# G from sums and differences of the weights' halves, and other slots for chunk 1's even parts

**Trace summary.** The page is one execution under the profiler, slowest core; times in us unless marked ns, Lnnn a source line. Parts: engine busy times, 40 slices in busy tenths (PEclk is TensorE's granted clock), DMA queues, the critical chain, the costliest instruction groups (busy, mean ns, idle before and its releaser), DMA issues.

```text
span 952.0 us, 11634 instructions
## 1 busy us (share of the span) xinstructions
PE 937.4 (98%) x4028; PEld 759.0 (80%) x4028; DVE 560.8 (59%) x835; ACT 584.6 (61%) x1004; POOL 650.2 (68%) x591
## 2 busy tenths in 40 slices
PE   7999989999999999999999999999999999999998
PEld 3578878888688888888788888888888888888886
DVE  5899899888398898897432442343334324333322
ACT  4576656767376676676566556556555555655554
POOL 4688879878298798778678557546645755665543
PEclk9999999999999999999999999999999999999999
DMA  8511100100310100200300200110020011001001
GB/s 282 180 61 42 44 1 1 44 25 0 75 58 23 54 23 12 98 1 1 118 14 1 87 1 1 43 44 1 1 87 1 0 44 44 1 1 44 0 1 44
DMA packets 25009, 38.19 MB, mean 40 GB/s; under 512 B 6537, under 2 KB 20233, under 8 KB 24196
## 3 DMA queue, kind: packets, MB, share of 16 engines
q1 hardware_dynamic: 24950, 37.44, 11.9%
HBM read 25.07 MB, written 12.35 MB: 39 GB/s over the span
## 4 chain that ended last, share of the span: by engine, by line
PE 86%; issue 0%; DVE 0%
PE PS L503 28%; PE PS L504 28%; PE PS L505 28%; PE PS L484 2%; DVE y L1002 0%; DVE eo L948 0%
## 5 line engine op out<-in xcount | busy, mean ns | idle before, releaser
L1323 POOL TENSOR_TENSOR g_lo<-h,g_hi 128x502 fp32r<-128x502 f32 x192 | 247.2, 1288 | 196.9 <-ACT g_hi L862 193.2
L1313 POOL TENSOR_TENSOR g_lo<-h,g_hi 128x502 fp32r<-128x502 f32 x192 | 251.1, 1331 | 79.5 <-ACT g_hi L829 78.8
L503 PE MATMUL PS<-g_lo,wo_hi 128*128 128x502 f32 x768 | 299.6, 390 | 1.4 <-issue 1.4
L504 PE MATMUL PS<-g_hi,wo_lo 128*128 128x502 f32 x768 | 298.9, 389 | 0.0
L505 PE MATMUL PS<-g_hi,wo_hi 128*128 128x502 f32 x768 | 297.6, 388 | 0.0
L824 ACT ACTIVATE PS<-h,slope 128x502 f32<-128x502 f32 x192 | 123.5, 675 | 81.1 <-DVE h L1053 81.0
L503 PEld LDWEIGHTS PS<-g_lo,wo_hi 128*128 128x128 f32 x768 | 144.6, 188 | 32.6 <-issue 2.1
L505 PEld LDWEIGHTS PS<-g_hi,wo_hi 128*128 128x128 f32 x768 | 144.6, 188 | 30.5
L504 PEld LDWEIGHTS PS<-g_hi,wo_lo 128*128 128x128 f32 x768 | 144.4, 188 | 29.3
L848 ACT ACTIVATE h<-h 128x502 f32<-128x502 f32 x144 | 89.2, 620 | 108.0 <-DVE h L1085 103.9
L862 ACT ACTIVATE g_hi<-h 128x502 fp32r<-128x502 f32 x192 | 119.9, 625 | 54.6 <-PE PS L505 45.5
(11 more groups left out here) (127 smaller groups left out, 1170.3 us busy)
## 6 DMA issues: line engine op xcount, KB each, us to landing
x_scratch<-y SPq DMA_DIRECT2D x12, 502.0 KB, 2.6
out_dram<-y SPq DMA_DIRECT2D x12, 502.0 KB, 3.4
xin<-xfold_dram SPq DMA_DIRECT2D x4, 1032.0 KB, 7.9
stage<-w_out_dram SPq DMA_DIRECT2D x16, 256.0 KB, 2.8
w_raw<-w_in_dram SPq DMA_DIRECT2D x8, 256.0 KB, 7.5
xin<-xfold_dram SPq DMA_DIRECT2D x2, 975.6 KB
trig_sb<-trig_dram SPq DMA_DIRECT2D x2, 754.0 KB, 14.3
x_even_raw<-x_scratch SPq DMA_DIRECT2D x3, 502.0 KB, 3.4
```

The lines of the kernel that those rows point to most:

```text
L503: nc.tensor.matmul(dst, a_hi, b_lo, start=first, stop=False, skip_group_check=more)
L504: nc.tensor.matmul(dst, a_lo, b_hi, start=False, stop=False, skip_group_check=more)
L1313: nc.gpsimd.tensor_tensor(g_lo[:, i, s, :], h[:, i, s, :], g_hi[:, i, s, :].bitcast(F32), ALU.subtract).then_inc(lo1_done, 1)
L1323: nc.gpsimd.tensor_tensor(g_lo[:, i, s, :], h[:, i, s, :], g_hi[:, i, s, :].bitcast(F32), ALU.subtract).then_inc(lo2_done, 1)
```

**Old kernel.**

| | us |
|---|---|
| median of 3 runs (lowest, highest) | 951.15 (950.83, 951.2) |
| the profiled execution's own time | 953.78 |
| its span in the profile | 952.0 |
| TensorE busy in the span | 937.4 (98%) |
| VectorE busy | 560.8 (59%) |
| ScalarE busy | 584.6 (61%) |
| GpSimd busy | 650.2 (68%) |

**Reference program.**

```python
X = np.fft.fft(x, axis=1)          # x: 2 x 3008 x 256
X = np.fft.fft(X, axis=2).real     # -> 6016 tokens of 256
h = X @ w_in                       # w_in: 256 x 2048
g = np.maximum(h, 0.0) + alpha * np.minimum(h, 0.0)
t = g @ w_out
h = t @ w_in2
g = h * (1.0 / (1.0 + np.exp(-h)))
return g @ w_out2
```

**Patch.** The cosine and sine matrices of size 256 have, at even frequencies, equal or opposite values in the two halves of the channels. So the two halves of `w_in` (128 rows each) are first added and subtracted (`w_sum`), by VectorE for pieces 0, 2 and 3 and by GpSimd for piece 1, and each piece takes two matmuls of 128 rows: the sum gives the even frequencies of both matrices, the difference the odd ones. The order of the channels in x follows (even ones first, then odd ones). ScalarE evacuates four half tiles for each piece and no longer makes a copy of the middle row (`G_row`); the middle column `g_mid` comes from a small transfer and one small matmul in place of 16 transfers. The factor `not_mid` goes from G to V's splits. The transforms wait for G's banks piece by piece, and those of V's even part for that part alone. In chunk 1 the even-part operations of VectorE stand in the slots 0, 1, 3, 4 and 7, 8, 10, 11, where they stood in 0 to 3 and 7 to 10.

```diff
+        w_sum = at("w_sum", WIDE, [F // PIECE, 2, PIECE], F32)
...
-            sp.dma_start(dm[:, 0], dmat[:, 0]).then_inc(dm_in[0], 16)
             load_w(0)
-            sp.dma_start(dm[:, 1], dmat[:, 1]).then_inc(dm_in[1], 16)
+            for r in range(2):
+                sp.dma_start(dm[:, r], dmat[:, r]).then_inc(dm_in[r], 16)
             load_x(0)
...
-            for n in range(F // PIECE):
-                sp.wait_ge(G_row_done, n + 1)
-                for t in range(n * PIECE // P, (n + 1) * PIECE // P):
-                    sp.dma_start(g_mid[:, t:t + 1], G_row[0:1, t * P:(t + 1) * P].rearrange("o (p n) -> o p n", n=1),
-                                 allow_slow_non_contiguous=True).then_inc(g_mid_in[n], 16)
+            sp.dma_start(eye_sb[0:FT, :], eye).then_inc(eye_in, 16)
             for q in range(4):
                 load_wo1(q)
+
+            sp.wait_ge(G_raw_done, F // PIECE)
+            for n in range(F // PIECE):
+                ts = slice(n * PIECE // P, (n + 1) * PIECE // P)
+                sp.dma_start(G_rows[ts, :], w_raw[0:1, n, 1, :].rearrange("o (t n) -> o t n", n=P)).then_inc(G_rows_in, 16)
...
-            def G_products():
-                for n in range(F // PIECE):
-                    for r in range(2):
-                        if n == 0:
-                            pe.wait_ge(dm_in[r], 16)
-                        for t in range(KT):
-                            if r == 0:
-                                pe.wait_ge(w_in[n][t], 16)
-                            last = nc.tensor.matmul(PS[:, (4 if r == 0 else 0) + n, :], dm[:, r, t, :], w_raw[:, n, t, :],
-                                                    start=(t == 0), stop=(t == KT - 1))
-                        last.then_inc(G_done, 1)
+            def G_product(n):
+                for r in range(2):
+                    if n == 0:
+                        pe.wait_ge(dm_in[r], 16)
+                    pe.wait_ge(w_sum_done[n], r + 1)
+                    nc.tensor.matmul(PS[:, 2 * n + r, :], dm[:, r, :], w_sum[:, n, r, :], start=True, stop=True).then_inc(G_done, 1)
...
+            pe.wait_ge(even_out[0], 1)
+            pe.wait_ge(eye_in, 16)
+            pe.wait_ge(G_rows_in, 16 * (F // PIECE))
+            nc.tensor.matmul(PS[:, 0, 0:FT], G_rows[0:FT, :], eye_sb[0:FT, :], start=True, stop=True).then_inc(g_mid_made, 1)
             pe.wait_ge(odd_out[0], 1)
...
             def G_evacuate(n):
+                half = P // 2
+                act.wait_ge(w_sum_done[n], 2)
+                act.wait_ge(G_done, 2 * n + 1)
+                nc.scalar.activation(w_raw[0:half, n, 1, :], PS[0:half, 2 * n, :], ACT.Copy)
+                nc.scalar.activation(w_raw[0:half, n, 0, :], PS[half:P, 2 * n, :], ACT.Copy)
                 act.wait_ge(G_done, 2 * n + 2)
-                nc.scalar.activation(w_raw[:, n, 0, :], PS[:, 4 + n, :], ACT.Copy).then_inc(G_raw_done, 1)
-                nc.scalar.activation(w_raw[:, n, 1, :], PS[:, n, :], ACT.Copy, scale=not_mid[:, 0:1]).then_inc(G_raw_done, 1)
-                nc.scalar.activation(G_row[0:1, n * PIECE:(n + 1) * PIECE], PS[0:1, n, :], ACT.Copy).then_inc(G_row_done, 1)
+                nc.scalar.activation(w_raw[half:P, n, 0, :], PS[0:half, 2 * n + 1, :], ACT.Copy)
+                nc.scalar.activation(w_raw[half:P, n, 1, :], PS[half:P, 2 * n + 1, :], ACT.Copy).then_inc(G_raw_done, 1)
...
+            def w_sums(n):
+                for t in range(KT):
+                    dve.wait_ge(w_in[n][t], 16)
+                nc.vector.tensor_tensor(w_sum[:, n, 0, :], w_raw[:, n, 0, :], w_raw[:, n, 1, :], ALU.add).then_inc(w_sum_done[n], 1)
+                nc.vector.tensor_tensor(w_sum[:, n, 1, :], w_raw[:, n, 0, :], w_raw[:, n, 1, :], ALU.subtract
+                                        ).then_inc(w_sum_done[n], 1)
...
-                if c == 1 and f < 4:
-                    eo_b(1, f)
-                if c == 1 and 7 <= f < 11:
-                    eo_b(2, f - 7)
+                if c == 1 and f in (0, 1, 3, 4):
+                    eo_b(1, (0, 1, 3, 4).index(f))
+                if c == 1 and f in (7, 8, 10, 11):
+                    eo_b(2, (7, 8, 10, 11).index(f))
...
+            w_sums(0)
             fold(0)
+            w_sums(2)
+            w_sums(3)
             fold(1)
             fold(2)
...
+            dve.wait_ge(g_mid_made, 1)
+            nc.vector.tensor_copy(g_mid[:, :], PS[:, 0, 0:FT]).then_inc(g_mid_out, 1)
             for c in range(CH):
                 phase1(c)
...
+            for t in range(KT):
+                pool.wait_ge(w_in[1][t], 16)
+            nc.gpsimd.tensor_tensor(w_sum[:, 1, 0, :], w_raw[:, 1, 0, :], w_raw[:, 1, 1, :], ALU.add).then_inc(w_sum_done[1], 1)
+            nc.gpsimd.tensor_tensor(w_sum[:, 1, 1, :], w_raw[:, 1, 0, :], w_raw[:, 1, 1, :], ALU.subtract).then_inc(w_sum_done[1], 1)
```

More of the change, by code:

```diff
@@ L56, in rows, with build @@
     return min(P, NP - j * P)
-def build(nc, xfold, trig, turn, dmat, mid_w, mid_fix, w_in1, w_out1, alpha, w_in2, w_out2, out):
+def build(nc, xfold, trig, turn, dmat, eye, mid_w, mid_fix, w_in1, w_out1, alpha, w_in2, w_out2, out):
     ctx = ExitStack()
@@ L89, in build @@
         a_sb = at("a_sb", o + 2 * PROD, [CW], F32)
-        G_row = at("G_row", o, [F], F32)
         o += 2 * PROD + 2048
@@ L99, in build @@
         y = at("y", o, [2, KT, CW], F32)
-        dm = at("dm", o, [2, KT, P], F32)
+        dm = at("dm", o, [2, P], F32)
         o += 2 * PROD
@@ L155, in build @@
         mid_diff = at("mid_diff", o + 1856, [ST], F32)
-        assert o + 1888 + SBUF0 <= SBUF_TOP
+        G_rows = at("G_rows", o + 1888, [P], F32)
+        eye_sb = at("eye_sb", o + 2400, [FT], F32)
+        assert o + 2464 + SBUF0 <= SBUF_TOP
         o = SBUF_TOP - SBUF0 - 2 * 4 * NPAIR * NA * P
@@ L187, in build @@
         stage_moved = [sem(f"stage_moved{j}") for j in range(4)]
-        g_mid_in = [sem(f"g_mid_in{n}") for n in range(F // PIECE)]
+        eye_in, G_rows_in, g_mid_made, g_mid_out = (sem(n) for n in ("eye_in", "G_rows_in", "g_mid_made", "g_mid_out"))
+        w_sum_done = [sem(f"w_sum_done{n}") for n in range(F // PIECE)]
         mid_stored, mid_in = sem("mid_stored"), sem("mid_in")
@@ L201, in build @@
         turned_u, turned_v, rot_u_done = sem("turned_u"), sem("turned_v"), sem("rot_u_done")
-        even_u_done, fold_v_done = sem("even_u_done"), sem("fold_v_done")
+        even_u_done, even_v_done, fold_v_done = sem("even_u_done"), sem("even_v_done"), sem("fold_v_done")
         eo_b_done, eo2_b_done, eo3_b_done = sem("eo_b_done"), sem("eo2_b_done"), sem("eo3_b_done")
@@ L211, in build @@
         even_out, odd_out, cos_out = [sem(f"even_out_{k}") for k in "UV"], [sem(f"odd_out_{k}") for k in "UV"], sem("cos_out")
-        G_done, G_raw_done, G_row_done = sem("G_done"), sem("G_raw_done"), sem("G_row_done")
+        G_done, G_raw_done = sem("G_done"), sem("G_raw_done")
         G_hi_done, G_lo_dve, G_lo_pool = sem("G_hi_done"), sem("G_lo_dve"), sem("G_lo_pool")
@@ L450, in _, with wait_folded @@
         def _(pe):
-            def G_products():
-                for n in range(F // PIECE):
-                    for r in range(2):
-                        if n == 0:
-                            pe.wait_ge(dm_in[r], 16)
-                        for t in range(KT):
-                            if r == 0:
-                                pe.wait_ge(w_in[n][t], 16)
-                            last = nc.tensor.matmul(PS[:, (4 if r == 0 else 0) + n, :], dm[:, r, t, :], w_raw[:, n, t, :],
-                                                    start=(t == 0), stop=(t == KT - 1))
-                        last.then_inc(G_done, 1)
+            def G_product(n):
[4 more added lines that the diff above has]
+                    nc.tensor.matmul(PS[:, 2 * n + r, :], dm[:, r, :], w_sum[:, n, r, :], start=True, stop=True).then_inc(G_done, 1)
             EVEN = (EVEN_0, EVEN_2)
             ODD = (ROT_C, ROT_S)
-            def wait_folded(b, j, q):
+            def wait_folded(b, j, q, even=False):
                 if b:
@@ L470, in wait_folded @@
                 elif q:
-                    pe.wait_ge(fold_v_done, j + 1)
+                    pe.wait_ge(even_v_done if even else fold_v_done, j + 1)
+                elif even:
+                    pe.wait_ge(even_u_done, j + 1)
                 else:
@@ L479, in transform @@
                 k = rows(j)
-                wait_folded(b, j, q)
+                wait_folded(b, j, q, parts == EVEN)
                 for n, what in enumerate(parts):
@@ L491, in mid_row @@
                 k = rows(j)
-                wait_folded(0, j, 0)
+                wait_folded(0, j, 0, True)
                 for n, (what, matrix) in enumerate(((EVEN_0, COS_4N), (EVEN_2, COS_2))):
@@ L538, in second_product @@
                 if c == 0 and f == 0:
-                    pe.wait_ge(even_out[0], 1)
+                    pe.wait_ge(g_mid_out, 1)
                     pe.wait_ge(odd_out[1], 1)
@@ L620, in phase2 @@
```

(65 more changed lines are left out.)

**Predicted.** TensorE was taken to bound the kernel nearly from end to end; 951.15 - 2.4 (waiting) - 0.3 (slow restart) + 0.3 (later front) = 948.75, say 948.7 us, range 946.0 to 951.3.

**Effect.** About level: a run takes 0.43% more time than it did.

The changed kernel takes 955.82 us (median of 5 runs, 955.26 to 956.64) against 951.15 us (950.82 to 951.2): 4.67 us slower, recorded ratio 1.0043 with a 95% interval of 1.003 to 1.0056. The profiled execution took 956.05 us; its span is 954.3 us, only 2.3 us over the 952.0 us before, because the profile before held a stall of its own near 120 us (the 4.30 us operation of the earlier trace rows).

A forecast was written before the change was run, and what follows sets the result against it.

The forecast's parts named there:

- The gain from the moved operations: Chunk 1's even-part operations on VectorE: their new slots save 2.4 us of TensorE waiting and 0.3 us of slow restart.
- about 0.3 us later: Ahead of chunk 0, VectorE's chain: four sums add 2.9 us, a lost wait saves 2.29 us, after a somewhat earlier fold(0).
- 2.9 us for the four sums: VectorE ahead of fold(1): four added sums, priced at 0.72 us each by the 128x516 operation.
- the rival that it named: VectorE sum at the front, or operation behind GpSimd's rotation, caught for another 3.6 us: 952.3 us; no separate chance given.
- 2.29 us wait: VectorE at the front: its wait for the third x tile goes, since sixteen small g_mid transfers leave the queue.
- somewhat earlier: VectorE at the front: fold(0) was to come somewhat earlier than before; no size given.
- The saving on TensorE: G's products at the front: 16 matmuls become 8, about 8 us less TensorE work, not booked because products wait for sums.
- the last product end near 20 to 21 us: G's last product on TensorE ends then, so the transforms, which began at 21.19 us, start about when they did.

**Why the prediction was wrong.**

The forecast was 948.7 us, faster; the kernel became 4.67 us slower. Two steps failed: a gain was booked that the median did not hold, and the front (all that comes ahead of chunk 0) was taken to be 0.3 us later, where it was 5.3 us later.

**The gain from the moved operations was not there to be had.** The prediction booked 2.4 us of waiting and 0.3 us of slow restart, because one even-part operation took 4.30 us in the profile before and TensorE waited 2.38 us behind it. But that profile's execution had itself taken 953.78 us, 2.63 us more than the median of 951.15, about the length of that stall. With the slots moved alone the kernel took 951.56 us against 951.82 us (ratio 1.0005, 0.9992 to 1.0018), with a span of 949.2 us and no such wait; and a profile with the old slots, of the kernel before with its first weights issued ahead of the matrices, had no such wait either (longest operation 962 ns). The stall was read rightly from the rows; what failed was to subtract a stall of one slow execution from a median that did not contain it.

**The front was not "about 0.3 us later" but 5.3 us.** The first product of chunk 0 began at 44.55 us instead of 39.25 us; behind it the changed kernel needs 909.8 us, and the kernel with only the slots moved 909.3 us. So the main cause of the outcome is the late start of chunk 0: the second table landed at 31.2 us instead of 26.8, and VectorE began to split G at 34.51 us instead of 30.44. The sum for the front had the first of these at nothing and the second too small. Three chains end close together there, and in the runs that leave one of them as the last, it alone holds the first product back by 2.9 to 5.4 us:

- *The second cosine and sine table.* In the profile of the change it landed at 31.2 us, before the change at 26.8 us. TensorE waited 3.09 us for it, and it was the last thing to hold the front. The prediction never asked when the tables land. Before the change TensorE began tile 1's transforms at 27.00 us, just behind the landing: the front had no slack for the tables. The change moved tile 0's middle row (1.43 us) behind tile 1's transforms and so brought TensorE to this wait with less work left to fill it. Without the sums and with the matrices loaded as before, TensorE waited 3.37 us for the table and the first product began at 44.62 us, 5.4 us late.
- *VectorE with the sums.* The prediction booked 2.9 us for the four sums; they took 3.55 us (17.90 to 21.45 us). It booked nothing for two operations of fold(0), which took 1.37 and 1.48 us where they took 0.43 and 0.42 us, while GpSimd made its own two sums: 2.0 us more. That is in kind the rival that it named, a VectorE operation caught beside GpSimd, though on other operations. With the wait for the table taken away (tiles 1 and 2 multiplied by the first table) the first product still began at 43.32 us, because TensorE then waited 1.98 us for VectorE. In an execution with the transfers nearly in step (old loads of the matrices) TensorE waited 1.02 us for VectorE, and the first product began at 42.16 us: 2.9 us late, 952.75 us. The Trainium skill (SBUF — State Buffer, "SBUF: two separate sides") has VectorE operations with two SBUF inputs and GpSimd operations that read SBUF lock each other out for a whole instruction; the trace agrees in kind, with 0.43 us becoming 1.37 us beside a GpSimd sum of 1.49 us.
- *The third x tile.* The prediction credited VectorE's 2.29 us wait for it, since the g_mid transfers leave the queue. The wait did shrink, to 0.30 us, but because VectorE came later: the tile landed at 27.9 us and not at 24.5 us. Those sixteen transfers were issued from 14.11 us on, behind the tile (8.26 us) and all tables, and without them the tile was no sooner. Nor was fold(0) "somewhat earlier": it began at 10.15 us, not at 9.17 us, since the first x tile was late too. Without sums and without the table's wait VectorE stood idle for 4.15 us for the third tile, the first product began at 42.58 us, and the kernel took 955.02 us.

This is why taking away one of these chains brought little: against the kernel before, timed beside each, the loss was 5.6 us without the sums (957.44 us), 5.3 us with the table's wait gone (956.0 us) and 4.5 us with the w_out transfers moved back (956.29 us). Only the old loads of the matrices, with the sums kept, gave back a good part, 2.5 us being left (953.35 us). What one chain gave back, the next one held, and the clock took the rest: after idling 1.98 us TensorE had a granted clock of 0.50, its lower level of 1.2 GHz, for 3.4 us, and without the sums and with w_out late the same twelve records took 6.96 us behind the 3.56 us wait and 3.96 us ahead of it. It was not so behind every wait: behind the changed kernel's own 3.09 us the twelve records took 4.04 us.

**The saving on TensorE was rightly left out, and the front still overrated.** The prediction let the last product end near 20 to 21 us. It ended at 24.5 us: the sums of piece 3 were done at 21.5 us, and with gaps between the bursts the granted clock was 0.50 in 13.2 to 16.6 us and again in 20.0 to 23.4 us. The windows of the change's profile (columns: us, then busy time and records of PE, PEld, DVE, ACT, POOL, granted clock, share and rate of the transfers):

```profile
13.20:16.60 3.40, 3.31 (x4) 1.12 (x4) 3.37 (x4) 1.55 (x4) 3.35 (x4) 0.50 1.03 386
16.60:20.00 3.40, 1.22 (x3) 0.40 (x3) 3.40 (x6) 2.64 (x5) 2.74 (x4) 1.00 1.08 271
20.00:23.40 3.40, 3.40 (x5) 1.40 (x5) 3.30 (x4) 2.36 (x4) 2.98 (x4) 0.50 1.00 186
```

**What makes the transfers late is shown only in part.** Two edits of the change touch them that the prediction gave no price: the matrices are loaded in rows of 512 B instead of 1 KB, and the first four w_out transfers are issued at 13.75 us, where they were issued at 33.06 us before. Each seems to have a share. The landings by the trace's semaphore events, one execution for each kernel:

| matrices' loads | w_out | kernels | third x tile landed us | second table landed us |
|---|---|---|---|---|
| as before | as before | 3 | 24.5 to 25.2 | 26.8 to 28.4 |
| as before | early | 2 | 25.3, 26.4 | 28.0, 29.8 |
| as changed | as before | 2 | 26.9, 27.2 | 29.8, 30.9 |
| as changed | early | 4 | 26.8 to 27.9 | 30.3 to 31.3 |

The loads show from the start: at 12 us the five kernels with the old ones had moved 3.26 to 3.44 MB, the six others 2.93 to 3.09 MB, of which at most 0.13 MB is that the new matrices are smaller. The order of the loads is not it (the first weights ahead of the matrices: 950.79 us, no change), nor are the sums (957.44 us without them). But the first row of the table is the kernel before, its slots moved or its loads reordered: the changed kernel with both edits taken back was not run, so that the two together make all of the lateness is not shown. Part varies from one execution to the next: two kernels with the same transfers up to that point had the first x tile at 8.9 and at 10.5 us. Why the rows should matter was not settled; other addresses of the arrays in memory were not tried.

**What to carry to other kernels.**

Before subtracting a stall, compare the profiled execution's own time with the median: a stall that the median does not hold is no gain. Where several chains end within a microsecond or two (here a table, a tile and VectorE's chain), price all of them, the arrival of data first: here lateness added to any one of them showed at once, and taking it from one showed only down to the next. An edit that moves or reshapes a transfer in a shared queue needs a price too, also when the transfer itself has time. Halving an engine's work behind a new dependency can cost more than it saves, when the engine then idles and restarts at a lower clock.

**What the runs showed of the hardware.**

Transfers of one queue landed in sixteen parts, and the spread from the first part to the last stayed or grew from one transfer to the next: 0.8, 0.8 and 1.4 us for the first x tile, the second and the first table before the change, 2.7, 2.4 and 3.5 us after it. The events do not name the part, so that it is the same parts that stay late is likely but not shown. The third x tile has 121 rows, and its data came in eleven parts; the second table, issued behind it, came in two groups. Landing times of the sixteen parts of the second table by the trace's semaphore events, us:

```text
before  21.5 21.6 21.8 22.2 22.3 | 25.2 25.2 25.2 25.2 25.4 25.6 25.6 25.7 25.8 26.1 26.8
after   20.6 23.8 24.1 24.3 25.0 | 26.2 26.6 26.7 27.3 27.3 27.4 27.4 27.4 28.6 30.3 31.2
```

Before the change five parts, as many as had no share of the tile, came 3 us ahead of the other eleven. The Trainium skill (DMA: Bandwidth & Descriptors, "Why a DMA increments its semaphore by 16 and not by 1") says that a transfer is spread over the largest number of engines up to 16 that divides the size of the slowest dimension on both sides, and that for a transfer like these the issuing sequencer posts the missing increments at once; 121 rows then use 11, and the trace agrees, with one early event and eleven landings for that tile.
